# A Fourier mixing stage regrouped: four mirrored token classes, and a final sum that reads the transposed x from PSUM

## The chip, the cores and the metric

The kernel runs on one core of a Trainium2 chip. Its time is the device time of one execution in microseconds (us). Below, PE is TensorE (matmuls and transposes), ACT is ScalarE, DVE is VectorE, POOL is GpSimd, and SP is SyncE, whose queue issues all the DMAs. Each engine takes its own instructions strictly in order; engines wait for one another at semaphores, by the counts that the code names.

## The reference

Eight batches of 576 tokens with 512 features go through three layers:

```
x   = linear attention of q, k, v                    # softmax(q) @ (softmax_over_tokens(k)^T @ v)
xk, xr = mixes of x with the previous token's x
x   = sigmoid(xr @ w_r) * (relu(xk @ w_k)**2 @ w_v)
u   = x + real(fft(fft(x, axis=tokens), axis=features))
un  = (u - mean(u)) / sqrt(var(u) + 1e-6)            # over features
out = u + relu(un @ w_ch1) @ w_ch2
```

Only the fourth line, the Fourier stage, is changed. The real part of the double transform is a cosine transform over tokens of a cosine transform over features, less a sine transform of a sine transform.

## The kernel before

The program has three phases. Phase one (0 to about 717 us) does attention and gated mixing and stores x, transposed with features on partitions, to a scratch tensor x2. Phase two (717 to 943 us) is the Fourier stage, one batch after another. Phase three (943 us to the end) is the last layer, the MLP, nine blocks of 512 tokens. Each float32 product is done as three float32r matmuls on a high and a low half of both operands (`split3`, lines 279 to 283): every operand is rounded by ACT to its high half, and DVE or POOL subtract it from the original to give the low half.

A batch of the Fourier stage goes so. SP loads x2T (128 partitions, 4 blocks of features, 576 tokens) with `load_x2T` (line 421). POOL adds and subtracts the two halves of the tokens (`fold_tokens`, line 1464) and folds the features of the odd columns (`fold_odd`); DVE folds those of the even columns (`fold_feat`, line 1125). ACT rounds the folds, POOL makes their low halves (`split_fold`, `fold_split`). On PE (`fourier`, line 679), six feature tiles of 96 tokens each take 12 matmuls into banks 6 and 7; ACT copies each to y_hi (line 938), DVE subtracts for y_lo (line 1324). Beside the first tiles PE transposes x by tiles of 96 tokens (`turn_x2`, banks 4 and 5), and ACT copies these to x2n. Then six token tiles follow, each with 18 matmuls (three blocks of 96 tokens, a cosine and a sine part) into one of two pairs of banks, and DVE's `make_u` (line 1252) adds cosine part, sine part and x2n to `ub` in six instructions; SP stores `ub`. PE's token tile n waits for the sum of tile n - 2 (line 712: `after(pe, u_ready, n - 1)`).

The folds of batch b + 1 are made beside the token tiles of batch b: SP loads x2T of b + 1 when POOL's folds and the transposes of b have read the one buffer, ahead of the stores of `ub` of batch b in its queue. The first batch's folds are made in the last half batch of phase one, by POOL and DVE. In the first and last batch, the high and low halves of the MLP's weights are made between these steps too (`chunk_hi`, `chunk_lo`). The last batch's `un` block is normalised and transposed between its last token tiles (`norm`, `turn`).

All orders are written out by hand, in one function per engine; nothing is planned by a compiler.

Of the kernel before, what the change touches and what calls it, by code (L numbers as in the profile page):

```python
# [32 lines left out]
def build(nc, q, k, v, mu_k, mu_r, w_k, w_v, w_r, w_ch1, w_ch2, ident_in, dft_even, dft_odd, dft_seq, x2_dram, u_dram, out):  # L33
# [15 lines left out]
    COS0, COSN = D // 4 - 1, D // 2 + 2  # L49
# [62 lines left out]
    even_hi, even_lo = (sb(two, f"even_{x}", [P, 2, D // 4], F32R) for x in ("hi", "lo"))  # L112
    odd_hi, odd_lo = (sb(two, f"odd_{x}", [P, 2, D // 2], F32R) for x in ("hi", "lo"))
    seq_hi, seq_lo = (sb(two, f"seq_{x}", [TOK, 2, 2, JT, HALF], F32R) for x in ("hi", "lo"))
    x2T = sb(two, "x2T", [P, NC, S])
    fold1 = sb(two, "fold1", [P, 2, NC, HALF])
    fold2 = sb(two, "fold2", [P, 2, 2, 2, HALF])
    fold_even = sb(two, "fold_even", [P, 2, HALF])
    x2n = sb(two, "x2n", [TOK, NT, D])
    ub = sb(two, "ub", [TOK, 2, D])  # L120
    fold_hi, fold_lo = (sb(two, f"fold_{x}", [P, 2, 2, 2, HALF], F32R) for x in ("hi", "lo"))
    y_hi, y_lo = (sb(two, f"y_{x}", [TOK, NT, D], F32R) for x in ("hi", "lo"))
# [6 lines left out]
    tables_end = sb(root, "tables_end", [P, 2 * (3 * D // 2 + 4 * JT * HALF) - 2 * NM * D])  # L129
    un = sb(root, "un", [P, NJ, D])  # L130
    unT_hi, unT_lo = (sb(root, f"unT_{x}", [P, NC, BLK], F32R) for x in ("hi", "lo"))
# [17 lines left out]
    chunks.append((dft_even.rearrange("(c p) n -> p c n", p=P), even_hi[:], even_lo[:]))  # L149
    chunks.append((dft_odd.rearrange("(c p) n -> p c n", p=P), odd_hi[:], odd_lo[:]))  # L150
    for a in range(2):
        for g in range(2):
            for t in range(JT):
                chunks.append((dft_seq[a, g, t * TOK:(t + 1) * TOK, :], seq_hi[:, a, g, t], seq_lo[:, a, g, t]))
# [56 lines left out]
    turned, turn_free = sem("turned"), sem("turn_free")  # L211
    sum_done, diff2_done, even_done = sem("sum_done"), sem("diff2_done"), sem("even_done")
    odd_ready, fold2_ready = sem("odd_ready"), sem("fold2_ready")
    fold_hi_done, fold_lo_done = sem("fold_hi_done"), sem("fold_lo_done")
    y_full, y_hi_done, y_lo_done = sem("y_full"), sem("y_hi_done"), sem("y_lo_done")
    pq_full = sem("pq_full")
    u_sum = sem("u_sum")
    u_ready = sem("u_ready")
    u_stored = [sem(f"u_stored{i}") for i in range(2)]
# [81 lines left out]
    def chunk_pair(first, x):  # L301
        steps = (3, 4, 5, 6, 7) if first else (3, 4, 5, 6, 10)
# [11 lines left out]
    def turns(b, i):  # L314
        i -= isinstance(b, int) and b == 0
        return range(2 * i, 2 * i + 2) if 0 <= i < JT else range(0)

    def by_columns(y):
        return y.rearrange("p (h two i) -> p h two i", h=2, two=2)

    def in_order(y):
        return y.rearrange("p (h i two) -> p h two i", h=2, two=2)[:, :, ::-1, :]
# [41 lines left out]
    def chunk_lo(n):  # L364
        src, raw, hi, lo = chunk_cols(n)
        e = nc.gpsimd if n % 2 else nc.vector
# [10 lines left out]
    def _(sp):  # L377
# [43 lines left out]
        def load_x2T(b):  # L421
            sp.dma_start(x2T[:], x2_dram[b]).then_inc(x2T_in, DMA)

        def batch(b, load):
# [5 lines left out]
            if isinstance(b, int) and b == B - 1:  # L430
                for n in range(V_READY, V_READY + NF + 1):
                    chunk_load(sp, n)
                wait_full(sp, use(b - 1, "xT", 7))
                for s in range(2):
                    sp.wait_ge(x2_stored[s], DMA * 4)
                load_x2T(0)
# [24 lines left out]
        def store_u(b, g, j):  # L461
            n = NT * b + (JT * g + j)
            slot = (JT * g + j) % 2
            sp.wait_ge(u_ready, n + 1)
            sp.dma_start(u_dram[bass.ds(b * S, S), :].rearrange("(n g) d -> g n d", g=2)[g, j * TOK:(j + 1) * TOK, :],
                         ub[:, slot]).then_inc(u_stored[slot], DMA)
# [4 lines left out]
        def fourier(b, first, last):  # L471
            if last:
                for n in range(DFT_READY + 10, W1_READY):
                    chunk_load(sp, n)
            if not last:
                sp.wait_ge(sum_done, b + 1)
                sp.wait_ge(diff2_done, b + 1)
                sp.wait_ge(turned, NT * b + NT)
                load_x2T(b + 1)
            if last:  # L480
                sp.wait_ge(turned, NT * B)
                sp.wait_ge(sum_done, B)
                sp.wait_ge(diff2_done, B)
                for s in range(2):
                    sp.wait_ge(u_stored[s], DMA * 3)
                load_un(0)
# [3 lines left out]
            if last:  # L490
                for n in range(W1_READY, W1_READY + NA):
                    chunk_load(sp, n)
            for i in range(NT):
                store_u(b, i // JT, i % JT)

        fourier(0, True, False)
        with sp.Fori(1, B - 1) as b:
            fourier(b, False, False)
        fourier(B - 1, False, True)


# [8 lines left out]
        sp.wait_ge(pq_full, NT * B)  # L510
        load_ures(0)
        for s in range(2):
            sp.wait_ge(u_stored[s], DMA * 3 * B)
# [21 lines left out]
    def _(pe):  # L535
# [143 lines left out]
        def fourier(b, last):  # L679
            def turn_x2(i):  # L680
                g, j = i // JT, i % JT
                after(pe, turn_free, NT * b + (i - 1))
                for c in range(NC):
                    mm = pe.transpose(bank[4 + i % 2][0:TOK, c * P:(c + 1) * P],  # L684
                                      x2T[:, c, 2 * TOK * j + g:2 * TOK * (j + 1):2], ident[:])
                mm.then_inc(turned, 1)

            for g in range(2):
                pe.wait_ge(fold_hi_done, 4 * b + (2 * g + 2))
                pe.wait_ge(fold_lo_done, 4 * b + (2 * g + 2))  # L690
                for j in range(JT):
                    i = JT * g + j
                    after(pe, y_lo_done, NT * b + (i - 1))
                    y, tok = bank[6 + i % 2][0:TOK, :], slice(j * TOK, (j + 1) * TOK)
                    for c in range(2):
                        split3(y[:, c * P:(c + 1) * P], fold_hi[:, g, 0, c, tok], fold_lo[:, g, 0, c, tok],
                               even_hi[:, c], even_lo[:, c], True, True)
                    for c in range(2):
                        mm = split3(y[:, D // 2:D], fold_hi[:, g, 1, c, tok], fold_lo[:, g, 1, c, tok],
                                    odd_hi[:, c], odd_lo[:, c], c == 0, c == 1)  # L700
                    mm.then_inc(y_full, 1)
# [864 lines left out]
```

## Time and profile before

| | us |
|---|---|
| median of three runs | 1748.48 |
| lowest and highest | 1746.9, 1752.27 |
| span of the profiled execution, first to last instruction | 1747.4 |
| PE busy in it | 1649.5 |
| DVE, ACT, POOL busy | 820.3, 500.8, 324.8 |
| Fourier stage on PE, first feature matmul to first MLP matmul | 717.5 to 942.9 |

The profile has no time of its own for the execution beside the span; the median of the runs lies 1.1 us above it. A row of the timeline gives start, duration, engine, line, operands, and in brackets the idle time ahead of the instruction and what ended it. Durations of matmuls overlap, since they are pipelined: what a matmul costs is read from one start to the next.

### The profile page before, as it was taken

To read this page: it belongs to the slowest core of one execution; us is meant where nothing else is said; L and a number is where in the kernel's file an instruction comes from. 1 tells how busy PE (TensorE), PEld (TensorE's weight loads), DVE (VectorE), ACT (ScalarE), POOL (GpSimd) and SP (SyncE) were. 2 spreads that over 40 slices of the span, in tenths; PEclk is the share of its full clock that TensorE was granted. 3 is DMA by queue.
4 is the path that set the end of the run, shared out by engine and by line. 5 is a ranking of instruction groups with operands and counts; after the bars stand their busy time and mean duration, and the time that the engine had idled before them with its cause. 6 is when DMAs were issued, how large, how long until landed. Compare 5 with 4: busy or idle time off the path is not lost.

```text
span 1747.4 us, 26216 instructions
## 1 busy us (share of the span) xinstructions
PE 1649.5 (94%) x9872; PEld 1481.2 (85%) x9872; DVE 820.3 (47%) x1458; ACT 500.8 (29%) x902; POOL 324.8 (19%) x157
## 2 busy tenths in 40 slices
PE   4799999999999999899989999999999999999998
PEld 3698989898989899888988888888888888888887
DVE  6867585848484844767666231312121313121311
ACT  3444444444444443432333211111111111111110
POOL 2232231313121212666562100000000000000000
PEclk9899999999999999999998999999999999999999
DMA  7531403041313002322234220202010101001000
GB/s 154 120 85 36 95 14 95 19 89 37 76 42 74 14 23 69 118 95 78 90 99 144 65 73 1 72 0 72 0 62 10 51 21 37 35 26 46 23 26 24
DMA packets 154715, 100.97 MB, mean 58 GB/s; under 512 B 118576, under 2 KB 128560, under 8 KB 153648
## 3 DMA queue, kind: packets, MB, share of 16 engines
q1 hardware_dynamic: 154672, 100.38, 20.5%
q8 instruction: 28, 0.46, 0.1%
q14 instruction: 15, 0.12, 0.0%
HBM read 72.04 MB, written 28.31 MB: 57 GB/s over the span
## 4 chain that ended last, share of the span: by engine, by line
PE 70%; DVE 13%; issue 8%; ACT 5%; DMA 2%; POOL 2%; ACTq 0%; DVEq 0%; SPq 0%; POOLq 0%
PE bank L281 22%; PE bank L283 21%; PE bank L282 21%; DVE sq_lo L1160 2%; DVE sq L1166 2%; PE bank L585 2%; DVE kmix L1110 1%; ACT kn L791 1%; DVE qmax L1036 1%; PE bank L684 1%; DVE kvn L1030 1%; ACT relu L839 1%; PE bank L574 1%; DMA x2T<-x_scratch 1%; PE bank L676 1%
## 5 line engine op out<-in xcount | busy, mean ns | idle before, releaser
L1376 DVE SCALAR_TENSOR_TENSOR h_lo<-bank,h_hi 128x512 fp32r<-128x512 f32 x144 | 99.6, 691 | 566.0 <-ACT h_hi L970 566.0
L970 ACT ACTIVATE h_hi<-bank 128x512 fp32r<-128x512 f32 x144 | 86.1, 598 | 646.0 <-PE bank L283 646.0
L281 PE MATMUL bank<-unT_hi,w_hi 128*128 128x512 f32 x576 | 225.3, 391 | 1.4 <-DVE unT_lo L1318 1.4
L283 PE MATMUL bank<-unT_hi,w_lo 128*128 128x512 f32 x576 | 224.8, 390 | 0.0
L282 PE MATMUL bank<-unT_lo,w_hi 128*128 128x512 f32 x576 | 224.8, 390 | 0.0
L281 PE MATMUL bank<-sq_hi,wv_hi 128*128 128x288 f32 x512 | 161.6, 316 | 27.6 <-DVE sq_lo L1160 25.9
L281 PE MATMUL bank<-xk_hi,wk_hi 128*128 128x288 f32 x512 | 158.2, 309 | 2.3 <-DVE sq L1166 1.4
L282 PE MATMUL bank<-xk_lo,wk_hi 128*128 128x288 f32 x512 | 153.0, 299 | 0.0
L283 PE MATMUL bank<-xk_hi,wk_lo 128*128 128x288 f32 x512 | 152.6, 298 | 0.0
L283 PE MATMUL bank<-sq_hi,wv_lo 128*128 128x288 f32 x512 | 151.9, 297 | 0.0
L282 PE MATMUL bank<-sq_lo,wv_hi 128*128 128x288 f32 x512 | 151.9, 297 | 0.0
L281 PEld LDWEIGHTS bank<-sq_hi,wv_hi 128*128 128x128 f32 x512 | 96.8, 189 | 38.9 <-DVE sq_lo L1160 36.1
L281 PEld LDWEIGHTS bank<-unT_hi,w_hi 128*128 128x128 f32 x576 | 108.6, 189 | 24.1 <-DVE unT_lo L1318 1.6
L282 PEld LDWEIGHTS bank<-unT_lo,w_hi 128*128 128x128 f32 x576 | 108.6, 189 | 22.6
L283 PEld LDWEIGHTS bank<-unT_hi,w_lo 128*128 128x128 f32 x576 | 108.5, 188 | 22.5
L1166 DVE SCALAR_TENSOR_TENSOR sq<-bank,relu 128x288 f32<-128x288 f32 x128 | 58.0, 453 | 139.0 <-ACT relu L839 138.2
L282 PE MATMUL bank<-w2b_lo,h_hi 128*128 128x512 f32 x288 | 112.2, 390 | 0.0
L283 PE MATMUL bank<-w2b_hi,h_lo 128*128 128x512 f32 x288 | 112.1, 389 | 0.0
L281 PE MATMUL bank<-w2b_hi,h_hi 128*128 128x512 f32 x288 | 112.1, 389 | 0.0
L831 ACT CAST sq_hi<-sq 128x288 fp32r<-128x288 f32 x128 | 55.4, 433 | 184.6 <-DVE sq L1166 178.0
L281 PEld LDWEIGHTS bank<-xk_hi,wk_hi 128*128 128x128 f32 x512 | 97.5, 190 | 5.1 <-DVE sq L1166 2.8
L1160 DVE TENSOR_TENSOR sq_lo<-sq,sq_hi 128x288 fp32r<-128x288 f32 x128 | 87.8, 686 | 29.7 <-ACT sq_hi L831 28.8
(173 smaller groups left out, 3743.7 us busy)
## 6 DMA issues: line engine op xcount, KB each, us to landing
kn<-in_k SPq DMA_DIRECT2D x64, 144.0 KB, 3.3
qn<-in_q SPq DMA_DIRECT2D x64, 144.0 KB, 3.4
vn<-in_v SPq DMA_DIRECT2D x64, 144.0 KB, 3.6
x_scratch<-x2o SPq DMA_DIRECT2D x64, 144.0 KB, 1.8
x2T<-x_scratch SPq DMA_DIRECT2D x8, 1152.0 KB, 5.2
u_scratch<-ub SPq DMA_DIRECT2D x48, 192.0 KB, 2.1
un<-u_scratch SPq DMA_DIRECT2D x9, 1024.0 KB, 7.8
ures<-u_scratch SPq DMA_DIRECT2D x9, 1024.0 KB, 5.8
```

The lines of the kernel that those rows point to most:

```text
L281: nc.tensor.matmul(out_, l_hi, r_hi, start=first, stop=False)
L282: nc.tensor.matmul(out_, l_hi, r_lo, start=False, stop=False)
L283: return nc.tensor.matmul(out_, l_lo, r_hi, start=False, stop=last)
L574: mm = pe.transpose(misc(u)[:, c * TOK:(c + 1) * TOK], qn[:, t, 2 * c:2 * c + 2, :].rearrange("p h d -> p (h d)"), ident[0:TOK, 0:TOK])
L585: pe.matmul(misc(u)[:, 0:HALF], kvn[:, c], qT[:, c, h * HALF:(h + 1) * HALF], start=True, stop=True).then_inc(misc_full[u[0]], 1)
L676: mm = pe.transpose(bank[6 + j % 2][:, c * P:(c + 1) * P], un[:, j, c * P:(c + 1) * P], ident[:])
L684: mm = pe.transpose(bank[4 + i % 2][0:TOK, c * P:(c + 1) * P], x2T[:, c, 2 * TOK * j + g:2 * TOK * (j + 1):2], ident[:])
L831: act.copy(sq_hi[:, f % RING], sq[:, f % 2]).then_inc(sq_hi_done, 1)
L970: act.activation(h_hi[:, f % RING], bank[4 + f % 2][:], ACT.Relu).then_inc(h_hi_done, 1)
L1160: dve.tensor_tensor(sq_lo[:, f % RING], sq[:, f % 2], sq_hi[:, f % RING].bitcast(F32), ALU.subtract).then_inc(sq_lo_done, 1)
L1166: dve.scalar_tensor_tensor(out=sq[:, f % 2], in0=bank[4 + f % 2][:, 0:HALF], scalar=0.0, in1=relu1[:], op0=ALU.max, op1=ALU.mult).then_inc ...
L1376: dve.scalar_tensor_tensor(out=h_lo[:, f % RING], in0=bank[4 + f % 2][:], scalar=0.0, in1=h_hi[:, f % RING].bitcast(F32), op0=ALU.max, op1 ...
```

## The change

Tokens are folded a second time. With t the token, x(t) + x(576 - t) and x(t) - x(576 - t) no longer are what is transformed in blocks of 96; instead the sum and difference of the token halves (near and far, 288 apart) are folded about their middle, which gives four classes of 144 tokens (145 in the first), each in two tiles of 72 (73). Features are folded once (sum and difference of halves of 256), not twice for the even columns.

- PE: eight feature tiles of 12 matmuls, each 130 columns wide, in banks 6, 7, 0, 1; six token tiles of 12 matmuls, 258 columns wide. The transposes of x go one ahead of each of the last two feature tiles, and the other four behind the token tiles 0 to 3.
- ACT copies the second half of a token tile (`qs`), and no longer x.
- DVE makes difference and sum of the two halves (`mix`), and adds them to x where the transpose has left it, in PSUM (`add_u`), with the mirrored columns read backward. It also makes the feature differences, the token differences, two of the class folds and three of four low halves; POOL makes the others.
- x2T has two buffers, `ub` six. SP loads x2T of batch b + 1 at the start of its part for batch b, behind the stores of batch b - 1.
- For batch 0 POOL makes all folds and low halves in phase one; DVE makes the low halves of the Fourier tables there.
- In the last batch `un` is transposed behind all token tiles, and normalised behind the last `add_u`.

```diff
@@ SP
+        def store_u(b, q):
+            sp.wait_ge(u_added, NT * b + (q + 1))
+            sp.dma_start(u_dram[bass.ds(b * S, S), :].rearrange("(n g) d -> g n d", g=2)[q // JT, q % JT * TOK:(q % JT + 1) * TOK, :],
+                         ub[:, q]).then_inc(u_stored[q], DMA)
...
+        def fourier(b, par, first, last):
+            if not last:
+                after(sp, x_full, NT * b)
+                after(sp, feat_sum, b)
+                after(sp, feat_diff, b)
+                load_x2T(b + 1, 1 - par)
...
+            for q in range(NT):
...
+                store_u(b, q)
@@ PE
+            def turn_x2(q):
+                after(pe, u_added, NT * b + (q - 1))
+                if q == 0:
+                    pe.wait_ge(x2T_in, DMA * (b + 1))
+                g, j = q // JT, q % JT
                 for c in range(NC):
...
+                mm.then_inc(x_full, 1)
+
+            def features(i):
...
+                if i in (2, 3):
+                    after(pe, ds_ready, NT * b)
+                elif i >= 4:
+                    pe.wait_ge(y_lo_done, TILES * b + (i - 3))
...
+            def tokens(q):
+                g, at = q // JT, slice(q % JT * TOK, (q % JT + 1) * TOK)
+                pe.wait_ge(y_lo_done, TILES * b + (4 if q == 0 else TILES))
...
+                if q >= 2:
+                    pe.wait_ge(ds_ready, NT * b + (q - 1))
+                for a in range(2):
+                    for t in range(2):
+                        i = 4 * g + 2 * a + t
+                        k = tile_len[i]
+                        mm = split3(bank[pq_bank(q) + a][0:TOK, 0:MN], seq_hi[0:k, 2 * g + a, t, at], seq_lo[0:k, 2 * g + a, t, at],
+                                    y_hi[0:k, i, 0:MN], y_lo[0:k, i, 0:MN], t == 0, t == 1)
+                mm.then_inc(pq_full, 1)
+
+            for i in range(TILES):
+                if i >= TILES - 2:
+                    turn_x2(i - (TILES - 2))
+                features(i)
+            for q in range(NT):
+                tokens(q)
+                if q + 2 < NT:
+                    turn_x2(q + 2)
             if last:
-                turn(0, range(2, NJ))
...
+                turn(0, range(NJ))
@@ ACT
+            def q_copy(q):
+                act.wait_ge(pq_full, NT * b + (q + 1))
+                after(act, ds_ready, NT * b + (q - 1))
+                act.copy(qs[:, q % 2], bank[pq_bank(q) + 1][0:TOK, 0:MN]).then_inc(q_copied, 1)
@@ DVE
+        def fold_features(b, par):
+            dve.wait_ge(x2T_in, DMA * (b + 1))
...
+            dve.tensor_tensor(fold[:, 2:4, 0:S], x[:, 0:2], x[:, 2:4], ALU.subtract).then_inc(feat_diff, 1)
...
+        def fold_tokens(b):
+            dve.wait_ge(feat_sum, b + 1)
+            dve.wait_ge(feat_diff, b + 1)
...
+        def fold_odd(b, x):
+            dve.wait_ge(tok_diff, b + 1)
+            dve.wait_ge(tok_sum, b + 1)
...
+        def mix(b, q):
+            s = q % 2
+            dve.wait_ge(q_copied, NT * b + (q + 1))
+            after(dve, u_added, NT * b + (q - 1))
+            dve.tensor_tensor(ds[:, s, 0], bank[pq_bank(q)][0:TOK, 0:MN], qs[:, s], ALU.subtract)
+            dve.tensor_tensor(ds[:, s, 1], bank[pq_bank(q)][0:TOK, 0:MN], qs[:, s], ALU.add).then_inc(ds_ready, 1)
+
+        def add_u(b, q):
+            at, s = D // 2 + 1, q % 2
+            dve.wait_ge(ds_ready, NT * b + (q + 1))
+            dve.wait_ge(x_full, NT * b + (q + 1))
+            after(dve, u_stored[q], DMA * b)
+            x = bank[4 + q % 2]
+            dve.tensor_tensor(ub[:, q, 0:at], x[0:TOK, 0:at], ds[:, s, 0, 0:at], ALU.add)
+            dve.tensor_tensor(ub[:, q, at:D], x[0:TOK, at:D], mirrored(ds[:, s, 1]), ALU.add).then_inc(u_added, 1)
...
+            for i in range(TILES):
+                y_rest(b, i)
                 if not last:
...
+                    if i == 1:
+                        fold_features(b + 1, 1 - par)
+                    if i == 3:
+                        fold_tokens(b + 1)
+                    if i in (4, 5):
+                        fold_odd(b + 1, i - 4)
+                w1_chunks(i)
+            for q in range(NT):
+                mix(b, q)
+                add_u(b, q)
+                if not last and 1 <= q < CLS:
+                    fold_lo(b + 1, q)
...
@@ POOL
+            for i in range(TILES):
+                if not last:
+                    if i == 0:
+                        fold_features(b + 1, 1 - par)
+                    if i == 3:
+                        fold_tokens(b + 1)
+                    if i == 5:
+                        fold_classes(b + 1)
+                w1_chunks(i)
+            for q in range(NT):
+                if not last and q == 0:
+                    fold_lo(b + 1, 0)
+                w1_chunks(TILES + q)
```

POOL's `fold_features` and `fold_tokens` are sums over 1152 elements per partition, its `fold_classes` two operations over about 576; DVE's are differences of the same sizes.

## Rows read from the trace of the kernel before

**Rows 1.** The page's first part: busy us (share of span) xinstructions

```profile
PE 1649.5 (94%) x9872; PEld 1481.2 (85%) x9872; DVE 820.3 (47%) x1458; ACT 500.8 (29%) x902; POOL 324.8 (19%) x157
```

**Rows 2.** Stretches: engines' busy us (xinstructions), granted clock, DMA share, GB/s

```profile
717.50:943.00 225.50, 203.79 (x1649) 197.74 (x1649) 154.16 (x407) 85.68 (x152) 135.31 (x69) 0.93 0.32 101
...
797.00:803.00 6.00, 6.00 (x32) 5.96 (x31) 3.62 (x14) 1.51 (x3) 5.22 (x4) 0.50 0.22 66
```

**Rows 3.** PE's waits, 717 to 943 us: total, times, longest

```profile
PE bank L281 <- DVE ub L1278: 15.4, 10, 2.6
```

**Rows 4.** PE timeline, token matmuls: start, duration, operands, [idle before <-releaser]

```profile
783.64 0.28 PE L281 MATMUL bank<-y_hi,seq_hi 96*96 96x258 f32 x1
...
794.20 0.28 PE L283 MATMUL bank<-y_hi,seq_lo 96*96 96x256 f32 x1
796.28 0.53 PE L281 MATMUL bank<-y_hi,seq_hi 96*96 96x258 f32 x1 [1.80 <-DVE ub L1278]
796.61 0.42 PE L282 MATMUL bank<-y_lo,seq_hi 96*96 96x258 f32 x1
...
800.04 0.42 PE L283 MATMUL bank<-y_hi,seq_lo 96*96 96x256 f32 x1
```

**Rows 5.** PE timeline, transposes of x and feature matmuls

```profile
776.45 1.17 PE L684 MATMUL bank<-ident,x2T 128*96 128x128 f32 x8 [0.67 <-ACT x2n L933]
777.37 0.30 PE L281 MATMUL bank<-even_hi,fold_hi 128*96 128x128 f32 x1
777.51 0.25 PE L282 MATMUL bank<-even_lo,fold_hi 128*96 128x128 f32 x1
...
777.85 0.25 PE L283 MATMUL bank<-even_hi,fold_lo 128*96 128x128 f32 x1
```

**Rows 6.** Groups of ACT's instructions by line, 100 to 715 us

```profile
L325 ACT COPY xT<-bank 128x288 f32<-128x288 f32 x56 | 22.4, 400 | 29.1 <-PE bank L585 26.5
```

**Rows 7.** DVE timeline, 700 to 800 us

```profile
700.49 0.46 DVE L1160 TENSOR_TENSOR sq_lo<-sq,sq_hi 128x288 fp32r<-128x288 f32 x1 [0.50 <-ACT sq_hi L831]
...
702.70 2.54 DVE L1160 TENSOR_TENSOR sq_lo<-sq,sq_hi 128x288 fp32r<-128x288 f32 x1 [0.50 <-ACT sq_hi L831]
...
760.87 0.42 DVE L1268 TENSOR_TENSOR ub<-x2n,bank 96x256 f32<-96x256 f32 x1 [0.90 <-PE bank L283]
761.21 0.41 DVE L1270 TENSOR_TENSOR ub<-x2n,bank 96x256 f32<-96x256 f32 x1
```

**Rows 8.** POOL timeline, 690 to 830 us

```profile
702.25 2.67 POOL L1469 TENSOR_TENSOR fold<-x2T 128x1152 f32<-128x1152 f32 x1
...
760.02 2.67 POOL L1469 TENSOR_TENSOR fold<-x2T 128x1152 f32<-128x1152 f32 x1 [5.02 <-DMA x2T<-x_scratch]
762.91 1.43 POOL L1479 TENSOR_TENSOR fold<-fold 128x576 f32<-128x576 f32 x1 [0.23 <-POOL fold L1469]
...
785.29 2.67 POOL L1469 TENSOR_TENSOR fold<-x2T 128x1152 f32<-128x1152 f32 x1 [7.58 <-DMA x2T<-x_scratch]
```

**Rows 9.** Groups of DVE's instructions by line, 100 to 715 us

```profile
L1093 DVE TENSOR_TENSOR kmix<-xT 128x1152 f32<-128x1152 f32 x14 | 18.9, 1347 | 0.0
```

**Rows 10.** SP timeline (DMA issues), 690 to 830 us and from 800

```profile
715.93 3.22 SPq L396 DMA_DIRECT2D x_scratch<-x2o  x4
...
779.87 0.38 SPq L422 DMA_DIRECT2D x2T<-x_scratch  x1
...
802.19 0.32 SPq L465 DMA_DIRECT2D u_scratch<-ub  x1
```

**Rows 11.** DVE timeline at the stage's end

```profile
932.76 0.17 DVE L1300 RECIPROCAL nrm<-nrm 128x4 f32<-128x4 f32 x1
...
934.22 1.91 DVE L1312 TENSOR_SCALAR un<-un,mv,nrm 128x512 f32<-128x512 f32 x4
```

**Rows 12.** PE timeline at the stage's end

```profile
940.28 1.26 PE L676 MATMUL bank<-ident,un 128*128 128x128 f32 x8 [0.28 <-DVE unT_lo L1318]
942.94 0.79 PE L281 MATMUL bank<-unT_hi,w_hi 128*128 128x512 f32 x1 [1.40 <-DVE unT_lo L1318]
```

More of the change, by code:

```diff
@@ L111, in build @@
     two = ExitStack()
[L112 to L122, printed above, removed]
+    feat_hi, feat_lo = (sb(two, f"feat_{x}", [P, 2, 2, YN], F32R) for x in ("hi", "lo"))
+    seq_hi, seq_lo = (sb(two, f"seq_{x}", [QT + 1, CLS, 2, HALF], F32R) for x in ("hi", "lo"))
+    x2T = sb(two, "x2T", [P, 2, NC, S])
+    fold = sb(two, "fold", [P, NC, S + 1])
+    ed = sb(two, "ed", [P, 2, NC, HALF + 1])
+    qs = sb(two, "qs", [TOK, 2, MN])
+    ds = sb(two, "ds", [TOK, 2, 2, MN])
+    gate_end = sb(two, "gate_end", [P, 1916])
+    g_hi, g_lo = (sb(two, f"g_{x}", [P, NC, S + 1], F32R) for x in ("hi", "lo"))
+    y_hi, y_lo = (sb(two, f"y_{x}", [QT + 1, TILES, YN], F32R) for x in ("hi", "lo"))
+    ub = sb(two, "ub", [TOK, NT, D])
     two.close()
@@ L301, in chunk_pair @@
     def chunk_pair(first, x):
-        steps = (3, 4, 5, 6, 7) if first else (3, 4, 5, 6, 10)
+        steps = (4, 6, 8, 9, 10) if first else (1, 3, 5, 8, 10)
         if x not in steps:
@@ L489, in fourier @@
                     chunk_load(sp, n)
-            if last:
-                for n in range(W1_READY, W1_READY + NA):
-                    chunk_load(sp, n)
[L493 to L499, printed above, removed]
+            for q in range(NT):
+                if last and q == 2:
+                    for n in range(W1_READY + 2, W1_READY + NA):
+                        chunk_load(sp, n)
+                store_u(b, q)
+            if first:
+                for n in range(DFT_READY + 10, W1_READY):
+                    chunk_load(sp, n)
+        fourier(0, 0, True, False)
+        with sp.Fori(0, B // 2 - 1) as i:
+            fourier(2 * i + 1, 1, False, False)
+            fourier(2 * i + 2, 0, False, False)
+        fourier(B - 1, 1, False, True)
         def load_ures(n):
@@ L1486, in folds, with fold_features @@
-        def folds(b):
-            fold_tokens(b, 0)
-            fold_odd(b, 0)
-            fold_tokens(b, 1)
-            fold_split(b, 0, 1)
-            fold_split(b, 0, 0)
-            fold_odd(b, 1)
-            fold_split(b, 1, 1)
-            fold_split(b, 1, 0)
-        def fourier(b, first, last):
-            for x in range(2 * NT):
-                if not last and x == NT:
-                    folds(b + 1)
+        def fold_features(b, par):
+            pool.wait_ge(x2T_in, DMA * (b + 1))
+            after(pool, g_hi_done, CLS * b)
+            after(pool, g_lo_done, 3 * b)
+            after(pool, g_lo_first, b)
+            x = x2T[:, 1 - par]
+            pool.tensor_tensor(fold[:, 0:2, 0:S], x[:, 0:2], x[:, 2:4], ALU.add).then_inc(feat_sum, 1)
+            if isinstance(b, int) and b == 0:
+                pool.tensor_tensor(fold[:, 2:4, 0:S], x[:, 0:2], x[:, 2:4], ALU.subtract).then_inc(feat_diff, 1)
@@ L1500, in fourier, with fold_lo, w1_chunks @@
+        def fold_lo(b, c):
+            of = slice(class_at[c], class_at[c + 1])
+            pool.wait_ge(g_hi_done, CLS * b + (c + 1))
+            pool.tensor_tensor(g_lo[:, :, of], fold[:, :, of], g_hi[:, :, of].bitcast(F32),
+                               ALU.subtract).then_inc(g_lo_done if c else g_lo_first, 1)
+        def fourier(b, par, first, last):
+            def w1_chunks(x):
                 if first or last:
```

448 lines of the change are left out of this document (194 added, 254 removed).

## The prediction

> **What bounds the kernel now.** I read the page's engine table first: the reader is to see that TensorE (PE) is busy 94% of the span [rows 1]. Then the stretches by time. The stage that the diff touches runs from 717.5 to 943 us, eight batches in 225.5 us (28.2 each, the longer first and last ones included); PE is busy 203.8 us of it, at a mean granted clock of 0.93 [rows 2]. The waits of PE in it say what takes the rest: in the main ten waits, 15.4 us, for the last add of an output tile (`ub`) by VectorE (DVE) [rows 3]. So PE bounds the stage and DVE's adds come second; fewer matmuls gain only as long as no wait takes their place. I then read the timelines of PE, DVE, GpSimd (POOL) and SyncE (SP) around one batch.
>
> **PE's own work, per batch.** Before: 72 feature matmuls, 24 transposes, 108 token matmuls. After: 8 tiles x 12 = 96 feature matmuls of 130 columns, 24 transposes, 72 token matmuls of 258 columns. A token matmul starts every (794.20 - 783.64)/89 = 0.1187 us (first and last of 90) [rows 4]. A feature matmul of 128 columns starts every (777.85 - 777.51)/4 = 0.085 us, and eight transposes take 777.37 - 776.45 = 0.92 us with their restart, four 0.46 [rows 5]. A new token tile is 12 x 0.1187 = 1.42 us, a new feature tile 12 x 0.085 = 1.02 us. PE then has 8.2 + 2.8 + 8.5 = 19.5 us of work a batch. That is not the period, for two reasons of order.
>
> **Reason one: four waits inside a batch.** PE runs tokens(q), then turn_x2(q+2), then tokens(q+1). turn_x2(q+2) overwrites the bank that holds x of q, so it waits for `u_added` of q, that is for the whole way of the tile that PE has just ended: ScalarE (ACT) copies 258 columns (0.40, as 288 columns take [rows 6]), DVE's mix is two operations and its add two, each 0.41 alone at about this width, and the second of two follows its first after 761.21 - 760.87 = 0.34 [rows 7]; I take 0.33. That is 0.40 + 2 x (0.33 + 0.41) = 1.88, and with 0.16 for the last matmul's drain beyond its pitch [rows 4] and hand-overs of about 0.03 each, 2.1 us from PE's last start. Behind the waiting transpose are the transposes and all later token tiles, in PE's one queue. A round is 0.46 + 1.42 + 2.1 = 4.0 us, of which PE works half; there are four (q = 0 to 3).
>
> **Reason two: a loop through the load.** On SP, load_x2T(b+1) stands behind the last store_u of batch b-1. DVE has fold_features(b+1), which waits for this load, between y_rest(1) and y_rest(2) of batch b, and PE's features(6) waits for y_rest(2). The second x2T buffer doesn't help, because the load isn't issued any earlier. Followed from the landing of one load (R) to the next:
>
> 1. R to the end of the folds. POOL's sum over 128x1152 takes 2.67 us, its 128x576 fold 1.43 [rows 8]; DVE's operation over 128x1152 takes 1.35 [rows 9]. Both now work on SBUF operands at the same time, and the trace shows what that does: DVE's `sq_lo`, 0.46 long at 700.49, took 2.54 beside POOL's operation that had begun at 702.25, while an add with an operand in PSUM, at 760.87, kept its 0.42 beside POOL's at 760.02 [rows 7, 8]. So the two folds over features go one after the other (2.67 + 1.35 = 4.0), and the two over tokens, which need both, as well: R + 8.0. Then fold_odd waits for POOL's token sum and stands ahead of y_rest(5), (6), (7): two folds of 576, half of 1.35 each, three y_rest at 0.33 to 0.41, and one of POOL's two class folds (1.43) in the way: 3.9. mix(0) and add_u(0): 1.6. Together 13.5. If nothing excluded the other it would be 9.4 (POOL's 5.3 in sequence, 2.5, 1.6); with both class folds in the way 15.1. The class folds read backward, which no row on POOL shows; I take 1.43, and twice that as the upper end. I take 13.5.
> 2. Three rounds to u_added(3): 12.1.
> 3. turn_x2(5), tokens(4), tokens(5) and drain: 0.46 + 2.84 + 0.16 = 3.5. The next batch's features begin here.
> 4. Its last ACT copy, mix and add: 2.0.
> 5. SP: one store issue 0.32, then the load; from its issue to POOL's release 785.29 - 779.87 = 5.4 [rows 8, 10]; with register work 5.9.
>
> The sum is 37.0 us a batch. The next batch's features (8.2) and its y parts go beside steps 4 and 5, so all that the shorter PE work saves there is hidden by the load.
>
> **Clock.** After the wait of 1.80 us at 796.28, 17 matmuls started every (800.04 - 796.61)/16 = 0.214 us [rows 4], and from 797 to 803 the granted clock was 0.50, 1.2 GHz, though PE was busy all the time [rows 2]. A token tile then costs 12 x 0.096 = 1.15 us more; five stand on the loop, 5.7 us. With four such waits a batch, and a longer one ahead of them, I take two thirds at 1.2 GHz: 4 us a batch; the ends are 0 and 5.7. The Trainium skill ("TensorE: Matmul & The Clock Gate", section "HAM oscillation — how this bites in real kernels") warns, as the abstract rule, only of idle gaps longer than the waits here; by it the rounds would regain 2.4 GHz soon after the longer wait, and the sum would have next to nothing for the clock. Our row, with half the clock after a wait of 1.80 us, speaks against reading it so.
>
> **Sum.** SP's stores of x2 end their issue at 715.93 + 3.22 = 719.15 [rows 10] and land about 2 us later; the load for batch 1 follows and lands at 726.5 (batch 0). Six loops to the load in batch 6: 6 x 37.0 = 222, and 3 us for the w1 parts that DVE and POOL also split in batch 0: 951.5. Steps 1 to 3 there: 29.1, so batch 7 begins at 980.6. It has no folds: features 8.2, two transposes 0.9, the first token tile with its way 3.6, rounds 12.1, step 3 3.5: 1008.9. Exit: 2.0 for the last add, then, now all behind it, the normalisation (from 932.76 to 934.22 + 1.91 = 936.13, 3.4 [rows 11]) and the transposes of `un`, a pair of which takes 942.94 - 940.28 = 2.7 and the pair before it, which it waits for in part, an estimated 1.7 more [rows 12]: 1018.7, where the MLP now starts at 942.94. That is +76 us, and 8 x 4 = 32 of clock: +108. On the span of 1747.4 that is 1855; the runs' median lies 1.1 above the span, so I say 1856. The entry I cost at nothing: the folds of batch 0 move from DVE to POOL beside the last half of phase one, where DVE's sq_lo can wait behind them (up to the 2.1 by which the one at 702.70 was longer [rows 7], for four or five of them, partly covered by the next up matmuls) and DVE takes over POOL's last table halves, while the first features needn't wait for the last folds any more; -2 to +5, taken as 0. More u buffers, the removed x2n copy and two fewer small DVE adds a tile cost or give nothing, because ACT and DVE wait in the rounds anyhow.
>
> **Rivals.**
> - *The same loop at 2.4 GHz*: 1747.4 + 76 + 1.1 = 1824. For: the clock was 1.00 in most of the stage. Against: the halved rate after one wait [rows 4]. The Trainium skill's rule above would give about this.
> - *The same loop at 1.2 GHz in all token tiles*: 76 + 46 = +122, 1870; with both class folds in the way and twice as long, up to 1900.
> - *The load comes in time*, so only the four waits count: a batch is 8.2 + 0.9 + 3.6 + 12.1 + 3.5 = 28.3, about the 28.2 of now; with the later exit 717.5 + 226.4 + 9.8 = 953.7, so 1759, and 1748 if the matmuls of the narrower feature tiles started every 0.07 us. For: two x2T buffers. Against: SP's order.
> - *PE-bound after all, faster*: DVE's adds end before PE reaches the transposes, as they mostly do now (15.4 us of waits in 48 tiles). A batch is 19.5, the MLP starts at 717.5 + 156 + 9.8 = 883.3: 1689. It decides if the way of a tile takes less than PE's queue ahead of the transpose; that queue is empty by the code's order, so I see hardly a way to it.
> - *Fewer matmuls in name only*: 168 against 180 a batch; if PE were the bound at the rate of the 256-column ones for all, nothing is saved: within this of now, 1750.
>
> **Chances.** Loop with mixed clock 0.55, at full clock 0.16, at low clock 0.15: 0.86 slower. Load in time 0.07 (slower 0.02, same 0.03, faster 0.02), PE-bound 0.05 (faster), in name only 0.02 (same). Within 0.3% (5 us) a measurement here can't tell a difference. Faster 0.07, same 0.05, slower 0.88. Range: from the loop without exclusion and at full clock, 1824 - 7 x 4.1 = 1795, to 1895, near the low-clock rival's upper end.
>
> **What would show it.** In the profile after: PE's longest waits by sum are those of the transposes on add_u (about 30 of 2 us or more) and of a feature tile on y_lo; DVE's fold_features waits for the x2T load some 4 us in every batch; batches repeat every 37 to 43 us; the granted clock is 0.5 to 0.7 over most of the stage; DVE operations on SBUF alone run up to 2.7 us long. It is wrong if batches repeat in under 30 us, if the load lands ahead of y_rest(1), or if PE doesn't stop between token tiles.

## The result, and the profile after

The changed kernel takes 1922.64 us (median of 4 runs, 1919.35 to 1924.42) against 1748.5 us: a ratio of 1.0991, 95% interval 1.0974 to 1.1008. The forecast was 1856 in a range of 1795 to 1895, so the sign was right and the size wrong, by 67 us.

The page's first part and its row of the granted clock, of the kernel after (the first answers to [rows 1]):

```profile
PE 1707.5 (89%) x9776; PEld 1510.9 (79%) x9776; DVE 834.2 (43%) x1381; ACT 488.9 (25%) x916; POOL 304.1 (16%) x137
...
PEclk8899999999999996656565699999999999999999
```

PE has 96 matmuls fewer and is busy 58 us longer. Some 20 us of this come from the MLP (below), the rest from the stage of the change: in its eight of the forty slices the clock is down at 0.5 to 0.6. The waits from 690 to 1150 us (total, times, longest) answer to [rows 3]:

```profile
PE bank L704 <- DVE ub L1300: 96.1, 32, 9.0
PE bank L289 <- DVE y_lo L1283: 33.6, 7, 9.5
```

15.4 us in ten waits for the last add have become 96.1 in 32, four in each batch, all at the transposes (L704), and 33.6 more in seven waits of a feature tile for y_lo. SP's issues show how a batch repeats (they answer to [rows 10]):

```profile
719.79 3.20 SPq L416 DMA_DIRECT2D x_scratch<-x2o  x4
...
724.47 0.34 SPq L442 DMA_DIRECT2D x2T<-x_scratch  x1
...
775.66 0.35 SPq L442 DMA_DIRECT2D x2T<-x_scratch  x1
...
824.62 0.38 SPq L442 DMA_DIRECT2D x2T<-x_scratch  x1
...
1009.07 0.37 SPq L442 DMA_DIRECT2D x2T<-x_scratch  x1
```

From load to load a batch takes 51.2, 49.0, and then (1009.07 - 824.62)/4 = 46.1 us. Two of these batches as stretches (us, busy us of PE, PEld, DVE, ACT, POOL, granted clock, DMA share, GB/s; they answer to [rows 2]):

```profile
824.60:871.40 46.80, 31.00 (x198) 29.27 (x197) 19.82 (x39) 8.01 (x19) 12.64 (x5) 0.57 0.17 53
871.40:917.00 45.60, 29.60 (x192) 27.99 (x192) 19.83 (x39) 7.53 (x18) 12.66 (x5) 0.61 0.15 50
```

No engine fills the batch. What the time goes through, DVE's timeline first, from the landing of a load:

```profile
784.60 1.36 DVE L1256 TENSOR_TENSOR fold<-x2T 128x1152 f32<-128x1152 f32 x1 [11.09 <-DMA x2T<-x_scratch]
...
788.50 1.36 DVE L1262 TENSOR_TENSOR ed<-fold 128x1152 f32<-128x1152 f32 x1 [1.86 <-POOL fold L1493]
...
792.47 1.90 DVE L1269 TENSOR_TENSOR fold<-ed 128x576 f32<-128x576 f32 x1 [2.28 <-POOL ed L1501]
...
797.95 0.41 DVE L1300 TENSOR_TENSOR ub<-bank,ds 96x255 f32<-96x255 f32 x1
```

POOL's timeline of the same folds:

```profile
784.62 3.84 POOL L1493 TENSOR_TENSOR fold<-x2T 128x1152 f32<-128x1152 f32 x1 [25.13 <-DMA x2T<-x_scratch]
788.54 3.82 POOL L1501 TENSOR_TENSOR ed<-fold 128x1152 f32<-128x1152 f32 x1
792.44 1.31 POOL L1509 TENSOR_TENSOR fold<-ed 128x580 f32<-128x580 f32 x1
```

Two operations that begin together take 1.36 and 3.84 us where POOL's takes 2.67 alone [rows 8]: it all but stands still while DVE's runs (1.36 + 2.67 = 4.0). At 792.47 it is the other way: POOL's began first, and a DVE operation of half the size takes 1.90. The folds do exclude each other, as step 1 had it. The Trainium skill ("SBUF — State Buffer", section "SBUF: two separate sides") says the same of a VectorE operation with two operands in SBUF beside GpSimd, and this trace agrees.

PE's timeline, the rounds behind it (they answer to [rows 4, 5]):

```profile
798.41 1.10 PE L704 MATMUL bank<-ident,x2T 128*96 128x128 f32 x4 [6.34 <-DVE ub L1300]
799.16 0.56 PE L289 MATMUL bank<-y_hi,seq_hi 73*96 73x258 f32 x1
799.52 0.42 PE L290 MATMUL bank<-y_lo,seq_hi 73*96 73x258 f32 x1
...
801.68 0.42 PE L291 MATMUL bank<-y_hi,seq_lo 72*96 72x258 f32 x1
804.13 1.10 PE L704 MATMUL bank<-ident,x2T 128*96 128x128 f32 x4 [2.04 <-DVE ub L1300]
...
809.84 1.10 PE L704 MATMUL bank<-ident,x2T 128*96 128x128 f32 x4 [2.04 <-DVE ub L1300]
...
815.55 1.10 PE L704 MATMUL bank<-ident,x2T 128*96 128x128 f32 x4 [2.04 <-DVE ub L1300]
```

Each round is 5.71 us, with a wait of 2.04. Its token matmuls start every (801.68 - 799.52)/10 = 0.216 us and its four transposes take 799.16 - 798.41 = 0.75: all of it at 1.2 GHz. Over the next batch's rounds, 844.8 to 861.9, the granted clock is 0.50.

In the last batch, which has no folds in the way, the fall itself can be seen. Its first token tile and the way behind it run at a granted clock of 1.00, the next round at 0.70, the one after it at 0.50, and no wait of PE in between is longer than 2.04 us:

```profile
1061.20:1065.50 4.30, 2.29 (x25) 2.06 (x23) 2.49 (x8) 1.88 (x5) 1.74 (x2) 1.00 0.13 47
...
1069.89:1075.61 5.72, 3.68 (x17) 3.31 (x17) 2.70 (x7) 1.41 (x3) 0.52 (x1) 0.50 0.39 126
```

The end of the stage, and something that the prediction had not:

```profile
1098.33 0.80 PE L289 MATMUL bank<-unT_hi,w_hi 128*128 128x512 f32 x1 [1.40 <-DVE unT_lo L1338]
```

The MLP begins here, so it takes 1922.6 - 1098.3 = 824.3 us, where it took 1747.4 - 942.9 = 804.5 [rows 12]. That is 19.8 us in code that the change does not touch. PE's groups from 1150 to 1747 us, after:

```profile
L290 PE MATMUL bank<-unT_lo,w_hi 128*128 128x512 f32 x419 | 165.5, 395 | 0.0
...
L291 PE MATMUL bank<-w2b_hi,h_lo 128*128 128x512 f32 x208 | 82.1, 394 | 0.0
...
L291 PE MATMUL bank<-w2c_hi,h_lo 128*128 128x512 f32 x112 | 43.9, 392 | 0.0
```

and before:

```profile
L282 PE MATMUL bank<-unT_lo,w_hi 128*128 128x512 f32 x424 | 165.1, 389 | 0.0
...
L283 PE MATMUL bank<-w2b_hi,h_lo 128*128 128x512 f32 x224 | 87.2, 389 | 0.0
...
L283 PE MATMUL bank<-w2c_hi,h_lo 128*128 128x512 f32 x112 | 43.8, 391 | 0.0
```

The last number but one is the mean ns of one. It grew by 5 to 6 ns at a granted clock of 1.00 in both (one starts every 0.233 us, before every 0.227), and by 1 ns in the group of w2c.

### The profile page after: what moved, and what is told of

Same layout as the page of the kernel before. It is cut to its first block, busy times and chain, and to the rows that moved or that the text cites. A ratio compares the mean times of both kernels' runs of the same rounds, so it can differ in the third digit from the quotient of the medians.

```text
span 1922.6 us, 26082 instructions
## 1 busy us (share of the span) xinstructions
PE 1707.5 (89%) x9776; PEld 1510.9 (79%) x9776; DVE 834.2 (43%) x1381; ACT 488.9 (25%) x916; POOL 304.1 (16%) x137
## 4 chain that ended last, share of the span: by engine, by line
PE 70%; DVE 13%; issue 6%; ACT 4%; DMA 3%; POOL 2%; SPq 0%; DVEq 0%; ACTq 0%; POOLq 0%
PE bank L289 22%; PE bank L291 21%; PE bank L290 21%; DMA x2T<-x_scratch 2%; PE bank L704 2%; DVE sq_lo L1162 2%; DVE sq L1168 2%; PE bank L603 2%; DVE kmix L1130 1%; ACT kn L820 1%; DVE qmax L1056 1%; PE bank L694 1%; DVE kvn L1050 1%; DVE ub L1300 1%; DVE ds L1291 1%
## 5 line engine op out<-in xcount | busy, mean ns | idle before, releaser
L704 PE MATMUL bank<-ident,x2T 128*96 128x128 f32 x192 | 48.0, 397 | 96.1 <-DVE ub L1300 96.1
L289 PEld LDWEIGHTS bank<-unT_hi,w_hi 128*128 128x128 f32 x576 | 108.6, 188 | 27.8 <-DVE unT_lo L1338 1.8
L704 PEld LDWEIGHTS bank<-ident,x2T 128*96 128x96 f32 x192 | 29.7, 185 | 107.2 <-DVE ub L1300 106.7
```

The costliest lines, as they stand in the source:

```text
L289: nc.tensor.matmul(out_, l_hi, r_hi, start=first, stop=False)
L704: mm = pe.transpose(bank[4 + q % 2][0:TOK, c * P:(c + 1) * P], x2T[:, 1 - par, c, 2 * TOK * j + g:2 * TOK * (j + 1):2], ident[:])
```

## The experiments

Each is timed beside the kernel before (1748 to 1749 us), and its edit is one to the changed kernel unless it says otherwise.

### The two orders: the load, and the transposes

**a_load_early**: SP issues the load of batch b + 2 in batch b, as soon as its last transpose is done.

```diff
@@ SP fourier(b)
-            if not last:
-                after(sp, x_full, NT * b)
-                after(sp, feat_sum, b)
-                after(sp, feat_diff, b)
+            if first:
                 load_x2T(b + 1, 1 - par)
...
+                if q == 4 and not (isinstance(b, int) and b > B - 3):
+                    sp.wait_ge(x_full, NT * b + NT)
+                    load_x2T(b + 2, par)
                 store_u(b, q)
```

> The changed kernel with one thing moved: the load of x2T for batch b+2 is issued in batch b ahead of store_u(4) (as soon as the transposes of b have read the buffer), no longer behind store_u(5). Loop theory (the prediction's): in the changed kernel DVE stands 5.4 us before fold_features in each of batches 1 to 6, because the load lands late; that wait goes, the load leaves the loop, and about 6 x 5.4 = 32 us go with it: 1890. Rival (only the four waits in the token rounds count, the wait for the load has other work behind it): 1922, within 5 us.

1862.75 us (1.0657, 1.0638 to 1.0675). The stretch from one load to the next:

```profile
838.53:873.99 35.46, 26.97 (x194) 25.61 (x193) 19.29 (x39) 7.80 (x18) 10.99 (x5) 0.64 0.21 67
```

DVE's folds wait for the load once (5.7 us) instead of seven times, so the loop through the load (reason two) is real. Taking it away gives 60 us, where I expected 32: I had counted only the wait that is seen. The load now lands so early that POOL's sum runs ahead of DVE's folds (843.89 against 847.24), and from the first fold to `u_added(0)` a batch takes 9.6 us (847.24 to 856.86) instead of 13.8. PE still has its 32 waits for the adds, 81.0 us.

**b_turn_late**: PE turns tile q + 1 behind token tile q, when the adds that free its bank are a whole tile back.

```diff
@@ PE fourier(b)
                 tokens(q)
-                if q + 2 < NT:
-                    turn_x2(q + 2)
+                if 1 <= q < NT - 1:
+                    turn_x2(q + 1)
```

> The changed kernel with PE's transposes of x moved one token tile back: tokens(0), tokens(1), turn_x2(2), tokens(2), turn_x2(3), ... so that each transpose's wait for add_u lies under another token tile. Loop theory: from u_added(0) to the next batch's features the changed kernel takes 23.4 us (three rounds of 5.7 and 6.3); the queue then is bound by PE or DVE, 2.2 us a tile at 2.4 GHz and up to 3.5 at 1.2: 8 to 13 us, so 10 to 15 us a batch are saved, 80 to 120 in all: 1800 to 1845, and the granted clock rises above 0.7. Rival (the loop through the load and the folds alone sets the period; what is saved in the rounds comes back as a longer wait for the load): within 15 us of 1922.

1853.64 us (1.0611, 1.0593 to 1.063), 69 us less; the range ended at 1845. PE's waits (total, times, longest):

```profile
PE bank L289 <- DVE y_lo L1283: 66.6, 14, 8.7
...
PE bank L704 <- DVE ub L1300: 3.9, 3, 2.8
```

The waits of reason one are gone, from 96.1 to 3.9 us. The clock is not back: it is 0.60 over the batch from 805.19 to 843.19, where I expected over 0.7. What is late next is y_lo: DVE's folds stand ahead of it and wait for the load, 42.1 us in seven waits.

**c_both**: both edits.

> Both of the two edits, the early load and the late transposes. Loop theory: a batch is about 3 us to y_rest(1), 13.8 through the folds to u_added(0), 8 to 13 to the last token tile: 25 to 30 us, where the changed kernel has 46: 1770 to 1810. If the two waits were one and the same (one edit enough), it would equal the better of the two single ones.

1817.8 us (1.0398, 1.0381 to 1.0415): 105 of the 129 us that the two gave alone, 8 us over the range, and still slower than before. A batch takes 33 us, where 25 to 30 were expected. PE's waits:

```profile
PE bank L289 <- DVE y_lo L1285: 44.6, 12, 7.6
...
PE bank L706 <- DVE ub L1302: 4.0, 3, 2.8
```

A third cause, which neither order touches, is tested under "DVE's order": DVE's folds, stopped by POOL's, stand between y_rest(1) and y_rest(7), and token tiles wait for these.

### The MLP: where its operands lie

`unT`, `h` and w2c lie in SBUF behind a stretch of unused room whose size follows from the stage's buffers: 1024 bytes a partition before (`tables_end`), 4224 after (`x2T_first`, `x2T_end`), a shift of 3200. Theory: the distance from w1, w2a and w2b (ahead of it) to unT and h (behind it) sets the rate of their matmuls; w2c moves with h, so it keeps its own.

**d_before_shift**: the kernel *before* with 3200 bytes more of unused room there.

```diff
-    tables_end = sb(root, "tables_end", [P, ... - 2 * NM * D])
+    tables_end = sb(root, "tables_end", [P, ... - 2 * NM * D + 800])
```

> The kernel before, with nothing changed but 800 floats (3200 bytes a partition) of unused room ahead of un, unT, w2c and h, which puts these tiles where the changed kernel has them. In the changed kernel the MLP's 512-column matmuls start every 0.233 us, before 0.227, at the same granted clock, and the MLP takes 20 us more; no MLP instruction was changed. Address theory (where the moving and the stationary operand lie to one another sets the rate): here as well 0.233, +20 us, 1768. Rival (something else of the changed program, or of that execution): 0.227 and 1748.

1769.31 us (1.0127, 1.0109 to 1.0146): 21 us slower by an edit that computes nothing. Its groups from 1000 to 1700 us:

```profile
L283 PE MATMUL bank<-w2b_hi,h_lo 128*128 128x512 f32 x236 | 93.1, 394 | 0.0
...
L283 PE MATMUL bank<-w2c_hi,h_lo 128*128 128x512 f32 x128 | 50.2, 392 | 0.0
```

**e_after_shift**: the kernel after with 896 bytes more, 3200 + 896 = 4096 from before.

```diff
-    x2T_end = sb(root, "x2T_end", [P, NC * S - NJ * D])
+    x2T_end = sb(root, "x2T_end", [P, NC * S - NJ * D + 224])
```

> The changed kernel with 224 floats more of unused room ahead of unT, w2c and h, so that these tiles lie 4096 bytes further than in the kernel before, no longer 3200. Address theory, in the form that the rate depends on a distance that repeats after a power of two up to 4096 bytes: the MLP's 512-column matmuls start every 0.227 us again, 20 us less: 1902. Rivals: the rate depends on the distance in another way, or it was not the distance: 0.233 and 1922.

1903.2 us (1.0877, 1.0859 to 1.0895). Its groups from 1150 to 1900 us:

```profile
L291 PE MATMUL bank<-w2b_hi,h_lo 128*128 128x512 f32 x268 | 104.3, 389 | 0.0
...
L291 PE MATMUL bank<-w2c_hi,h_lo 128*128 128x512 f32 x144 | 56.2, 390 | 0.0
```

19.4 us come back, nearly all of the MLP's 19.8. Both directions agree: 394 or 395 ns at a distance that differs by 3200 bytes, 389 at one that differs by 4096 or by nothing. So the place of the operands in SBUF is the cause. That it is the distance between the two, and not the place of one, rests on w2c alone, which moves with h. In unbroken runs its matmuls start every 0.228 us in before and e and every 0.229 in after and d, a quarter of what the others shift by: the distance is the likelier reading, not a proven one.

### DVE's order

**f_spread**: c_both, with DVE's token difference behind y_rest(5), and its class folds and low halves behind the adds of the output tiles.

```diff
@@ DVE fourier(b), on top of c_both
-                    if i == 3:
+                    if i == 5:
                         fold_tokens(b + 1)
-                    if i in (4, 5):
-                        fold_odd(b + 1, i - 4)
...
                 add_u(b, q)
-                if not last and 1 <= q < CLS:
-                    fold_lo(b + 1, q)
+                if not last:
+                    if q < 2:
+                        fold_odd(b + 1, q)
+                    if q in (2, 4, 5):
+                        fold_lo(b + 1, max(q - 2, 1))
@@ ACT: split_fold(b + 1, q - 1) for 1 <= q <= CLS
```

> The early load and the late transposes, and DVE's folds for the next batch taken out of the way of y_rest: fold_tokens behind y_rest(5), fold_odd behind add_u(0) and add_u(1), fold_lo behind add_u(2), (4), (5), ACT's splits one token tile later. Loop theory: in the kernel with both edits a batch takes 33 us, of which 9 to 10 are the folds ahead of y_rest(5) to (7), with PE waiting, and the token tiles run at 1.2 GHz behind that wait. With the folds out of the way PE has 19.5 us of work a batch and short waits, so 21 to 24 us at a clock near 1: 8 x 9 to 12 us less than that kernel's 1818, so 1725 to 1745, the MLP's 20 us still in it. Rival (DVE, 16 us of work and POOL's exclusion, bounds the batch wherever the folds stand): 28 us or more, over 1775.

1766.27 us (1.0087, 1.0069 to 1.0104): 51 us gained, 21 us over the theory's range and below the rival's bound. In the profiled execution, the longest of four (1775.78 us), the loops take 27.5 to 27.8 us, and the last one 23.4:

```profile
780.11:807.66 27.55, 26.21 (x194) 25.36 (x193) 21.57 (x40) 7.68 (x18) 9.33 (x5) 0.69 0.28 87
...
863.14:886.51 23.37, 21.50 (x194) 20.13 (x193) 20.84 (x39) 7.42 (x18) 9.34 (x5) 0.89 0.29 93
```

The same matmuls keep PE busy 26.2 us in one loop and 21.5 in the other: the theory missed because it took a clock near 1, and most loops had 0.69. DVE, the rival's bound, is busy 21.6 of the 27.55 us.

**g_spread_shift**: the same with e's 896 bytes.

> The same with the 224 floats of room. If the address theory holds as stated: 20 us less than the kernel without the room, 1705 to 1725, faster than the kernel before by 1 to 2.5%. If not: as the kernel without it.

1750.34 us (median of ten, 1742.74 to 1761.27; 1.0006, 0.9982 to 1.003): 16 us less than f, level with the kernel before, and 25 us over the range, which was built on f's. The time goes with the clock here: the mean granted clock is 0.965 in the fastest execution and 0.949 in the slowest. What is left in the order is in DVE's timeline:

```profile
838.42 1.36 DVE L1258 TENSOR_TENSOR fold<-x2T 128x1152 f32<-128x1152 f32 x1 [1.89 <-DMA x2T<-x_scratch]
...
842.33 1.36 DVE L1264 TENSOR_TENSOR ed<-fold 128x1152 f32<-128x1152 f32 x1 [1.21 <-POOL fold L1496]
```

DVE waits here twice with y_rest operations ready behind it; PE's waits for y_lo are 15.2 us in 12.

**j_spread2**: g, with all of DVE's folds behind y_rest(5).

```diff
@@ DVE fourier(b), on top of g_spread_shift
-                    if i == 1:
+                    if i == 5:
                         fold_features(b + 1, 1 - par)
-                    if i == 5:
-                        fold_tokens(b + 1)
...
                 add_u(b, q)
+                    if q == 0:
+                        fold_tokens(b + 1)
+                    if q in (1, 2):
+                        fold_odd(b + 1, q - 1)
+                    if q in (3, 4, 5):
+                        fold_lo(b + 1, q - 2)
@@ ACT: split_fold(b + 1, q - 2) for 2 <= q
```

> The version g_spread_shift with DVE's feature difference not behind y_rest(1) but behind y_rest(5), its token difference behind add_u(0), the odd classes behind add_u(1) and add_u(2), its g_lo behind add_u(3) to add_u(5), and ACT's casts of the classes behind q_copy(2) to q_copy(5). Theory (what is left over the kernel before is TensorE waiting for y_lo, 15.2 us in 12 waits, because DVE stands behind GpSimd's sum or behind the load between two y_rest): these waits go, batches of 22 to 25 us, 1720 to 1740 us, faster than the kernel before. Rival (the late classes take their place: features(0) of the next batch waits for g_lo, or the load stays the last): 1745 to 1765 us, no gain.

1733.77 us, 0.9923 of before (0.9898 to 0.9948): the change with its orders mended is faster than the kernel before, by 15 us. Three batches as stretches, and its MLP (976 us on):

```profile
750.00:777.00 27.00, 25.54 (x195) 24.81 (x193) 17.89 (x40) 7.29 (x18) 10.70 (x5) 0.69 0.49 154
...
826.40:847.20 20.80, 19.08 (x195) 17.80 (x194) 19.61 (x41) 7.70 (x19) 10.72 (x5) 1.00 0.36 113
847.20:867.60 20.40, 18.83 (x193) 17.56 (x192) 19.02 (x40) 7.56 (x19) 10.70 (x5) 1.00 0.36 116
...
976.00:1720.00 744.00, 744.00 (x3348) 617.60 (x3347) 173.98 (x339) 97.98 (x175) 0.00 (x0) 1.00 0.09 33
```

With PE busy 19 of 20.4 us a batch is what the count of matmuls promised (the prediction's 19.5 of work); DVE, busy 19.0, is as near to its limit. The batches before these two take 27 to 23, with the clock at 0.69 to 0.88: as PE's waits for y_lo go (6.3 us in 4, in g 15.2), the clock comes up too, and this run does not part the two. The MLP begins at 924.97, 18.0 earlier than before.

### The clock

**h_fill**: the kernel after, with nine matmuls of 258 columns whose result nobody reads behind each of tokens(1), (2), (3), to fill PE's waits there.

```diff
                 tokens(q)
+                if 1 <= q < 4:
+                    for _ in range(9):
+                        pe.matmul(bank[6][0:TOK, 0:MN], seq_hi[0:QT, 0, 1, 0:TOK], y_hi[0:QT, 1, 0:MN], start=True, stop=True)
```

> The changed kernel with nine more matmuls of 258 columns on PE behind each of tokens(1), (2), (3), into a bank that nobody reads then: they lie in PE's wait for add_u, 2.04 us, and take 1.9 us at 1.2 GHz, 1.1 at 2.4. They compute nothing that is used. Clock theory (the rounds are 5.7 us and not 4.0 because PE, half idle in them, is granted 1.2 GHz): with PE busy all through the rounds the clock comes back within them; rounds of 4 to 4.6 us, and tokens(4), (5) and the next features at 2.4 GHz: 2 to 4 us a batch, 15 to 30 in all: 1892 to 1907. Rival (a round is as long as it is for another reason, and more work on PE is only more work): 1922 or up to 5 more.

1920.04 us (1.0968, 1.095 to 1.0986): within 3 us of the kernel after, so near the rival's number and far from the theory's. Three rounds as one stretch:

```profile
843.18:860.32 17.14, 16.85 (x75) 15.71 (x75) 5.90 (x15) 2.83 (x6) 0.00 (x0) 0.50 0.13 36
```

PE is busy 16.85 of 17.14 us, and the clock stays at 0.50. Filling the waits of the rounds alone does not bring it back.

**i_fill_all**: as many as fill all of PE's waits at 2.4 GHz.

```diff
+                if i == TILES - 2:
+                    for _ in range(40):
+                        pe.matmul(bank[2][0:TOK, 0:MN], ...)
                 features(i)
...
                 tokens(q)
+                if q == 0:
+                    pe.wait_ge(y_lo_done, TILES * b + 5)
+                if q < 4:
+                    for _ in range(18 if q else 65):
+                        pe.matmul(bank[6][0:TOK, 0:MN], ...)
```

> The changed kernel with matmuls whose results nobody uses (258 columns each, two constants, into a bank that is free): 40 ahead of features(6), 65 behind tokens(0) (there TensorE first waits until y_lo(4) is read), 18 behind each of tokens(1), tokens(2), tokens(3). They are sized to fill the waits of TensorE in one batch as these would be at 2.4 GHz (4.2, about 7, and 3 of about 2.0 us at 0.107 us for one matmul). Theory (the clock term of the loop, 7.8 us a batch, comes of TensorE's waits; with no waits left the clock is back at 2.4 GHz): batches repeat every 38 to 41 us instead of 46.5, the granted clock of a batch is over 0.9, 1860 to 1890 us. Rival (the clock stays at 1.2 GHz whatever fills the waits, as it did with 9 such matmuls in three of the waits): one costs 0.215 us, so they stick out of the waits by about 4.4 + 6 + 3 x 1.8 = 16 us a batch, batches of 60 us and more, 2010 to 2040 us.

1900.27 us (1.0855, 1.0795 to 1.0915). The total is 10 us over the theory's range; in the profiled execution (1909.13 us; two of the four took 1891) the theory holds for four loops of six. Stretches of this run, the first within the second loop and the others from load to load:

```profile
790.56:838.88 48.32, 48.32 (x235) 48.09 (x236) 15.78 (x31) 5.04 (x11) 10.95 (x5) 0.50 0.06 17
841.90:880.90 39.00, 38.81 (x375) 38.08 (x374) 20.07 (x40) 8.37 (x21) 12.76 (x5) 1.00 0.20 64
```

PE's rounds in the later batches:

```profile
861.68 0.68 PE L704 MATMUL bank<-ident,x2T 128*96 128x128 f32 x4 [0.19 <-DVE ub L1308]
...
863.64 2.32 PE L759 MATMUL bank<-seq_hi 72*96 72x258 f32 x18
...
865.83 0.68 PE L704 MATMUL bank<-ident,x2T 128*96 128x128 f32 x4
```

The first two loops, with the fillers at 1.2 GHz, take 55.7 and 62.6 us, as the rival has it. In the rest, the clock is 0.96 to 1.00, a round takes 865.83 - 861.68 = 4.15 us where it took 5.71, and a batch 39.0, 38.4, 39.4, 39.6 where it took 46.1. So the same loop, with PE's waits filled but those of DVE and for the load still there, costs 7 us a batch less at 2.4 GHz: the clock's share is shown, if anything too small, since a filler took (865.83 - 863.64)/18 = 0.122 us and not the 0.107 it was sized by. What brings the clock back is not shown: PE ran 48 us without a gap at 0.50, and the rate rose only after the next batch's feature matmuls had begun (in this run at 841.07, in the kernel after at 824.98).

## Why the prediction was right in kind and wrong in size

By its own steps, measured on the loop from 784.60:

- *Reason one, four waits a batch on add_u*: right. 32 waits; b takes them away. The first of a batch holds step 1 (6.34 us at 798.41). The others leave PE idle for 2.04 us, or 804.13 - 801.68 = 2.45 from its last start, against the 2.1 reckoned that way.
- *Reason two, the loop through the load*: right. DVE's first fold waits for the load in all seven batches, and a takes this away.
- *Step 1, R to u_added(0), 13.5*: 798.36 - 784.60 = 13.8, with the exclusion as worked out.
- *Step 2, three rounds, 12.1*: 17.1, nearly all of the excess the clock; at 2.4 GHz a round is 4.15 against 4.0 (i).
- *Step 3, 3.5*: 6.3, the clock again. *Step 4, 2.0*: 2.0.
- *Step 5, 5.9*: 7.2, from the last add at 823.79 to DVE's fold at 830.99, and 7.0 in the mean of the last five loops. The load is issued at 824.62, so 6.4 of it is the transfer, against 5.4 [rows 8, 10]; in the five it is 5.5 to 6.5. Why it is longer was not tested.
- *Clock, 4 us a batch*: this step failed. The excess of steps 2 and 3 is 7.8 in this loop (5.0 and 2.8), and i gives 7 for the clock, both above the upper end of 5.7. All five token tiles ran at 1.2 GHz, not two thirds of them, and so did the transposes, which the term left out: four take 0.75 where 0.46 was reckoned. [Rows 4] had shown the first: the rate stayed at half for all 17 matmuls after one wait of 1.80 us; I discounted the only row that bore on it.
- *Sum over the stage*: from the first landing (729.7) to the last (1015.5) six loops took 285.8 against 249 with clock, 37 us too little. The last five took 46.2 each against 41.0: 3.8 for the clock, 1.1 for step 5, 0.3 for step 1, 26 us in all. The first took 54.9 against 44, 11 us more: besides the clock, its load is issued behind six loads of MLP weights (772.15 to 775.2) and lands only after 784.60 - 775.66 = 8.9 us. Entry: the first fold at 729.7 instead of 726.5, since beside POOL's folds two low halves of the tables took DVE 5.35 us at 691.51 and PE waited 4.32 us for the sq_lo behind them (-2 to +5 was the bound). Batch 6 from its landing on, batch 7 and the exit: 82.8 against 75.2.
- *The MLP*: this failed too. It had no term, which means 0, and no reason was given for that; it cost 19.8. d and e show that this is the place of its operands. Neither the forecast nor a rival had it.

Together 37 + 3 + 8 + 20 = 68 us, the 67 that were missing. The rival with all token tiles at 1.2 GHz was nearest in the stage: its 122 us and the MLP's 20 are 142 of 175. Of the signs named, a batch of 37 to 43 us and DVE operations of up to 2.7 us did not come: batches take 46, and in the pairs that exclude each other it was mostly POOL's that stood still.

The rival "the load comes in time" was priced too low: a has the load in time, and its batch is 35.5 us, not 28.3, since 9.6 us of step 1 and the low clock (0.64) remain. "PE-bound after all" was put out of reach by the code's order, rightly for this kernel; in j, with the order changed, a batch comes to 20.4 us.

On the clock the Trainium skill ("TensorE: Matmul & The Clock Gate", section "HAM oscillation — how this bites in real kernels") gives a rule on idle gaps, and the prediction set the row against it. The runs side with the row: in the rounds of the kernel after, with waits of 2.04 us, and in i for 48.3 us with no wait at all, the clock was 0.50; and in the last batch it fell with no wait longer than 2.04.

## What to carry to other kernels

Fewer instructions on the bounding engine gain only what the order around it lets through: before counting matmuls, follow each wait's releaser to what stands ahead of it in *its* queue (here the adds behind PE's transposes, and folds ahead of y_rest), and follow a prefetch to the instruction that issues it, for two buffers are of no use behind the wrong store. The wait that is seen is not the price of a loop: taking the load out of it gave 60 us, not 32. Where one row shows 1.2 GHz behind a short wait, the whole stage at 1.2 GHz belongs into the range, transposes included: here it was the rule, not its upper end. After any change of buffers, compare the per-instruction time of a stage that nobody touched: here 11% of the loss stood in the MLP, and unused room of 896 bytes gave it back.

## What was not expected of the hardware

- A 128x512 matmul at a granted clock of 1.00 starts every 0.227 or every 0.233 us, by where its two operands lie in SBUF: 3200 bytes more between them slow it by 2.7%, 4096 more by nothing. Only these distances were tried; which others are slow is open, and so is the reason.
- A busy PE can stay at 1.2 GHz. In i it ran 48 us without a gap at 0.50: 24 feature matmuls and their transposes, then token matmuls, fillers and more transposes. In the places looked at in i (776.2 and 841.1) and in the kernel after (825.0) the rate rose once the next feature matmuls had begun. But in the kernel before it rose among token matmuls, with no feature matmul since 921.1 and PE at work without a gap since 929.3:

```profile
929.30:935.90 6.60, 6.60 (x31) 6.60 (x32) 6.00 (x22) 1.23 (x3) 1.27 (x1) 0.50 0.38 127
936.20:940.00 3.80, 3.80 (x32) 3.38 (x30) 3.80 (x14) 1.07 (x2) 0.00 (x0) 1.00 0.21 62
```

Why, these runs do not tell.
